# Attention and a channel MLP on one core: more unread products at the start, pair 1's keys loaded sooner and rounded by ACT, stores of u a slot sooner

### What is the reference?

```python
# batch 4, 8 heads, sequence 576, head size 64, d_model 512, rank 32
q_rot, k_rot = rotate(q), rotate(k)                  # rotary embedding
scores = q_rot @ k_rot.T / sqrt(64)
attn = exp(scores - max) / (sum + 1e-9)
x = attn @ v                                         # heads side by side: (4, 576, 512)
h = (x.T @ U) @ V                                    # mixing along the sequence, rank 32
u = x + h.T
out = u + relu(u @ w_ch1) @ w_ch2                    # 512 -> 2048 -> 512
```

### What does the change do?

There are nine unread products before the first scores in place of seven, and two more behind the scores of slot 1. SyncE issues the load of pair 1's keys directly behind that of its queries, ahead of the stacking of head 1. Pair 1 leaves `POOL_ROUNDS`: ACT rounds its queries in slot 3, its keys in slot 4 and its values in slot 6, and POOL takes both rests after both rotations. The stores of u stand one slot after their residual in place of two, and first in their slot.

```diff
-WARM_UP = 7
+WARM_UP, WARM_ON = 9, {1: 2}
-STACK, LOAD, LOAD_V, STORE_LAG = 5, 8, 4, 2
+STACK, LOAD, LOAD_V, STORE_LAG = 5, 8, 4, 1
-POOL_ROUNDS = range(1, 6)
+POOL_ROUNDS = range(2, 6)
+FIRST_ROUNDS = {3: 0, 4: 1}
 # SyncE
             sp.dma_start(raw[:, 1, :, 0], qk[1][:, :, 0]).then_inc(raw_loaded[1], 16)
+            sp.dma_start(raw[:, 1, :, 1], qk[1][:, :, 1]).then_inc(next_k, 16)
             sp.wait_ge(lo_split[1], 1)
             stack_k(sp, 0, 1)
-            sp.dma_start(raw[:, 1, :, 1], qk[1][:, :, 1]).then_inc(next_k, 16)
             sp.wait_ge(lo_split[0], 1)
             stack_q(sp, 0, 1)
             for n in range(SLOTS):
                 r, s = divmod(n, 2 * NT)
+                for b, what, t in mixes_of(n - STORE_LAG):
+                    if what == "residual":
+                        store_u(b, t)
                 if s == LOAD_V and 1 <= r and r + 1 < NPAIRS:
                     load_v(r + 1)
                 if s == STACK and r + 1 < NPAIRS:
...
                 if n == 0:
                     load(2)
-                for b, what, t in mixes_of(n - STORE_LAG):
-                    if what == "residual":
-                        store_u(b, t)
 # POOL
-                if s == SPLIT_Q + 1 and r not in POOL_ROUNDS:
+                if s == SPLIT_Q + 1 and r > 1 and r not in POOL_ROUNDS:
                     split_lo(r, 0)
-                if s == SPLIT_K + 1 and r not in POOL_ROUNDS:
+                if s == SPLIT_K + 1 and r > 1 and r not in POOL_ROUNDS:
                     split_lo(r, 1)
             prepare(1, ROPE_Q)
             prepare(1, ROPE_K)
+            split_lo(1, 0)
+            split_lo(1, 1)
             split_v(0)
 # ACT
                 if r + 1 < NPAIRS and r + 1 not in POOL_ROUNDS:
-                    if s == SPLIT_Q:
+                    if s == SPLIT_Q and r:
                         split_qk(r + 1, 0)
-                    if s == SPLIT_K:
+                    if s == SPLIT_K and r:
                         split_qk(r + 1, 1)
+                    if r == 0 and s in FIRST_ROUNDS:
+                        split_qk(1, FIRST_ROUNDS[s])
 # TensorE
+            def unread(count):
+                for _ in range(count):
+                    nc.tensor.matmul(ps[:, 7 * BANK:8 * BANK], hsum[:, 0:P], hsum[:, :], start=True, stop=True)
             pe.wait_ge(filled, 1)
-            for _ in range(WARM_UP):
-                nc.tensor.matmul(ps[:, 7 * BANK:8 * BANK], hsum[:, 0:P], hsum[:, :], start=True, stop=True)
+            unread(WARM_UP)
             for n in range(SLOTS):
                 if n < NTILES:
                     scores(n)
+                unread(WARM_ON.get(n, 0))
```

### What did one profiled run look like?

One profiled execution on the slowest core, in us unless ns is written; L12 is line 12 of the kernel. 1 busy time (PEld: TensorE's weight loads), 2 busy tenths in 40 slices (PEclk: granted clock), 3 DMA queues, 4 the chain that ended last, 5 costly groups with the idle time before them and its releaser, 6 DMA issues.

```text
span 747.0 us, 12334 instructions
## 1 busy us (share of the span) xinstructions
PE 712.3 (95%) x4306; PEld 643.4 (86%) x4306; DVE 405.1 (54%) x677; ACT 440.0 (59%) x948; POOL 464.9 (62%) x338
## 2 busy tenths in 40 slices
PE   8999986899999989999999999889999999999998
PEld 4888875899997879999999988888999889998986
DVE  4799997555557774444454566766565441112111
ACT  3788876676766656566656665666666343333341
POOL 3999865585768664764956867629423355656653
PEclk8899999999999999999999999999999999999999
DMA  7976685437474439347284383562523253434341
GB/s 191 238 223 186 176 248 133 164 105 200 130 236 137 146 98 280 118 154 234 85 233 163 106 223 110 153 184 83 152 72 113 81 193 128 167 130 169 127 169 72
DMA packets 73757, 117.84 MB, mean 158 GB/s; under 512 B 27040, under 2 KB 27168, under 8 KB 71904
## 3 DMA queue, kind: packets, MB, share of 16 engines
q1 hardware_dynamic: 73472, 116.68, 51.6%
q10 hardware_dynamic: 224, 0.36, 0.2%
HBM read 80.15 MB, written 9.44 MB: 120 GB/s over the span
## 4 chain that ended last, share of the span: by engine, by line
PE 76%; DVE 9%; ACT 7%; issue 6%; POOL 1%; DMA 1%; POOLq 0%; SPq 0%; ACTq 0%; DVEq 0%
PE ps L1146 25%; PE ps L1162 23%; PE ps L1045 8%; PE ps L1059 8%; PE ps L1080 6%; DVE negmax L875 3%; ACT prob L720 2%; PE ps L1017 1%; PE ps L1072 1%; ACT pth L731 1%; PE ps L1037 1%; ACT w2h L784 1%; DMA scratch_u<-xn 1%; ACT w1h L780 1%; DVE pth L888 1%
## 5 line engine op out<-in xcount | busy, mean ns | idle before, releaser
L657 POOL TENSOR_TENSOR w2l<-w2u,w2h 128x512 fp32r<-128x512 f32 x96 | 123.9, 1290 | 223.6 <-ACT w2h L784 223.6
L976 DVE SCALAR_TENSOR_TENSOR htl<-ps,hth 128x384 fp32r<-128x384 f32 x96 | 53.5, 557 | 184.5 <-ACT hth L791 184.0
L875 DVE TENSOR_REDUCE negmax<-ps 128x1 f32<-128x576 f32 (+1 forms) x160 | 120.2, 751 | 53.0 <-PE ps L1045 43.9
L720 ACT ACTIVATE prob<-ps,negmax 128x576 f32<-128x576 f32 (+1 forms) x160 | 117.9, 737 | 33.7 <-DVE negmax L875 32.6
L1146 PE MATMUL ps<-ub,w1h 128*128 128x384 f32 x384 | 132.9, 346 | 2.5 <-DVE utl L967 2.2
L731 ACT ACTIVATE pth<-ps 128x512 fp32r<-128x512 f32 (+1 forms) x156 | 87.5, 565 | 77.7 <-PE ps L1080 75.8
L1146 PE MATMUL ps<-ub,w1l 128*128 128x384 f32 x384 | 129.8, 338 | 0.0
L1146 PE MATMUL ps<-utl,w1h 128*128 128x384 f32 x384 | 129.6, 338 | 0.0
L651 POOL TENSOR_TENSOR w1l<-w1u,w1h 128x512 fp32r<-128x512 f32 x96 | 123.8, 1290 | 7.0 <-ACT w1h L780 7.0
L791 ACT ACTIVATE hth<-ps 128x384 fp32r<-128x384 f32 x96 | 47.0, 490 | 137.7 <-PE ps L1146 137.6
L1045 PE MATMUL ps<-stack 128*128 128x288 f32 x620 | 113.0, 304 | 9.5 <-ACT prob L720 9.3
(11 more groups left out here) (84 smaller groups left out, 1133.7 us busy)
## 6 DMA issues: line engine op xcount, KB each, us to landing
w1u<-in_w SPq DMA_DIRECT2D x96, 256.0 KB, 2.6
w2u<-in_w SPq DMA_DIRECT2D x96, 256.0 KB, 2.7
stack<-raw SPq DMA_DIRECT2D x60, 288.0 KB, 4.4
raw<-in_qk SPq DMA_DIRECT2D x14, 1152.0 KB, 5.6
stack<-raw SPq DMA_DIRECT2D x60, 144.0 KB, 3.9
v2u<-in_v SPq DMA_DIRECT2D x16, 320.0 KB, 3.9
ubu<-scratch_u SPq DMA_DIRECT2D x18, 256.0 KB, 3.6
out<-ubu SPq DMA_DIRECT2D x18, 256.0 KB, 3.2
```

The lines of the kernel that those rows point to most:

```text
L657: nc.gpsimd.tensor_tensor(w2l[:, at], w2u[:, at], w2h[:, at], ALU.subtract).then_inc(w2_lo, 1)
L720: nc.scalar.activation(tile_of(n, WT[t]).rearrange("p (c n) -> p c n", c=2), scores_of(n, WT[t]), ACT.Exp, bias=negmax[0:WT[t], t:t + 1], ...
L875: nc.vector.tensor_reduce(negmax[0:WT[t], t:t + 1], scores_of(n, WT[t]), AX.XY, ALU.max, negate=True).then_inc(maxed, 1)
```

### What were the times without the change?

| | us |
|---|---|
| median of three runs | 750.22 (749.95 to 750.39) |
| profiled execution, its own time | 748.85 |
| profiled execution, span of the trace | 747.0 |
| TensorE (PE) busy | 712.3 (95%) |
| DVE busy | 405.1 (54%) |
| ACT busy | 440.0 (59%) |
| POOL busy | 464.9 (62%) |
| mean granted TensorE clock | 0.989 |

### What did the forecast say?

In the first 27 us the bound was taken to be TensorE at its lower clock. Terms: +0.3 - 3 = -2.7 us, carried on; likeliest 747.5 us, 8 in 10 between 745.7 and 749.8; faster 0.73, same 0.19, slower 0.08.

### Faster or slower?

The kernel now needs 0.63% less time.

The changed kernel takes 744.40 us (median of 7 runs, 742.89 to 747.09), the kernel before 749.95 us beside it (747.40 to 750.55); the estimated ratio, which is not that of the two medians, is 0.9937, 95% interval 0.9916 to 0.9958. That is 4.7 us off, with an interval of 3.1 to 6.3. The likeliest time forecast was 747.5 us and the range ended at 745.7, so the kernel gained more than was forecast. The profiled execution took 745.13 us, above the median of its kernel; its span is 743.3 us, and its mean granted clock 0.998 against 0.989.

A forecast was written before the change was run, and what follows sets the result against it.

The forecast's parts named there:

- The clock: Before the first scores: two more unread products close TensorE's 1.90 us gap at no cost; clock stays at its upper level.
- The other side: At the start: clock falls anyway, two products take 3.8 us at its lower level, time 753 us; slower given 0.08.
- The two products behind the second score tile: They cost 1.88 us, about 1 us of it awaiting ACT; third tile at about 15.0 us against 14.74.
- What the start is worth: Nine groups up to 25 us halve from 10.3 to about 5.2 us; 3 us credited, net -2.7 us, carried on.
- Pair 1's keys on ACT: Keys loaded sooner, casts on ACT: POOL's last subtraction of pair 1 ends near 24 us against 26.24; stacks keep step.
- The stores: The moved stores add nothing: they only move ahead of loads that wait for later products.

The follow-up runs named there:

- the start alone: The changed kernel with STORE_LAG back at 2 and store_u back in its old place; 747.40 us (12 runs), ratio 0.9986.

### Why was the prediction right in direction and too small?

The main cause of the measured 4.5 to 4.7 us is two gains that lie far apart: about 2.2 to 2.5 us at the start, where TensorE's clock no longer falls, and about 2 us near 495 us, where DVE no longer waits for a store. These sizes come from traces: at tile 8's exponential the changed kernel leads by 2.52 us in one profiled execution and 2.38 in another, and between tiles 136 and 140 it wins another 2.3 us in both. Over whole runs, the stores' move alone took 0.9981 of the time before (0.9965 to 0.9997); all but the stores' move 0.9986 (0.9971 to 1.0001, not clear of noise); both 0.9937 and, measured again, 0.9940. Between executions with about equally many falls of the clock, the start is worth 1.9 to 2.6 us and the stores 1.3 to 2.2 us.

- **The clock.** The prediction had two more unread products fill the idle 1.90 us ahead of the first scores and hold the clock at its upper level. Right: the granted clock is 1.00 from 10 to 26 us, where it had been 0.50 from 14 to 22, and a score tile of head 0 takes 1.05 us in place of 1.80. The gap needn't close wholly: in a second profiled execution 0.73 us of it was left, and the clock held. The other side that the prediction gave, a clock that falls anyway and 753 us, did not come about.
- **The two products behind the second score tile.** Forecast: third tile at about 15.0 us, 0.3 us later than before. It began at 15.43, 0.7 us later than the 14.74 of before; 0.36 us of that stands already at the first scores (11.74 against 11.38). Whether these two products are needed to hold the clock is not shown, since no run leaves out them alone.
- **What the start is worth.** Forecast: 3 us less the delay, 2.7 us net, since exponentials and maxima take over as the bound. Right in kind: ACT is busy 4.00 of 4 us from 22 to 26 us. The lead is 2.52 us at tile 8 and is carried through more than 300 us, as forecast from TensorE being busy throughout later. Two executions with the old start differ by 0.51 us at that tile, so 2.52 and 2.7 can't be told apart.
- **Pair 1's keys on ACT.** Forecast: POOL is done with pair 1 near 24 us, so that nothing of the second pair holds up the sooner scores. It was done at 24.02. That this part was needed is shown: with the unread products alone the kernel took 747.88 us against 748.01, since TensorE then stood 1.60 us for the values' rest on POOL, and the clock fell behind that gap. With pair 1's part alone it took 748.70 us, a ratio of 1.0001, since TensorE at 0.50 of its clock was the bound. Neither half is worth anything measurable without the other. Whether it takes the sooner load, the rounding on ACT or both is not shown.
- **The stores: the step that failed.** "The stores add nothing: they only move ahead of loads that wait for later products." That looked at what stands behind a store in SyncE's order, and not at who waits for it to land. DVE's first product of the fourth batch's mixing overwrites the buffer that the third batch's stores read; in the kernel before it waited 2.33 us for the last of them, and TensorE 2.1 us behind it. With the stores moved alone, and the start that of before, that wait was gone and 2.3 us were won between tiles 136 and 140; with everything else and the old stores it was there again, 2.03 us. The term was set at 0; it is 2.3 us in the traces and 1.4 us (0.2 to 2.6) over the runs with the stores moved alone. Taking 2 us off the 747.5 forecast gives 745.5 us, near the 744.4 measured.
- **Which half of the stores' move.** One slot sooner in the old place took 0.9944 of the time before and had no wait either: the slot is what removes the wait. Its median, 745.03 us, is 1.9 us above the changed kernel's beside it, at a lower mean clock, so what the place adds stays open.

The row that says it was in the trace of the kernel before, among DVE's waits over the whole span:

```profile
DVE xn L934 <- DMA scratch_u<-xn: 2.3, 1, 2.3
```

The rows under the prediction come from the first 28 us and from one stretch at 360 to 420 us; none is from near 495 us. On the order of transfers, the Trainium skill (DMA: Bandwidth & Descriptors, section "Two DMAs through the same engine are not ordered") says that the ordering a kernel author has is the completion semaphore, and that descriptors of one queue of one DMA engine start in order but are pipelined. On the first the trace agrees: DVE's product began at 496.84, 5.5 us after its store was issued at 491.31, and not with the issue. The second no run here shows.

What stays open: the start alone gained 1.05 us over its 12 runs, against 2.2 us at the start of its trace. Its profiled execution, 2.1 us below that of before, doesn't show the shortfall. Its runs had a lower mean clock than the changed kernel's (0.9957 against 0.9974), which fits more falls of the clock later on; whether that kernel has them more often, or drew more of them in 12 runs, isn't settled.

### What carries over to other kernels?

A transfer that is moved has two sides: what stands behind it in its queue, and who waits on its completion, also for overwriting its source; look up the second among the waits of the whole span, by the name of the tile, before calling the move free. A gap closed ahead of a clock that falls is worth something only if the next gap doesn't come at once: here the unread products paid only together with the work that took POOL's rest out of TensorE's way. And where parts of a change act at places hundreds of microseconds apart, follow one event from tile to tile through both traces, and look for each step in the lead in a second pair of traces: the 2.3 us at the store came back in every one without the wait, while a step of 1.3 us near 131 us was a fall of the clock that one execution had and another hadn't.

### What did the runs show of the hardware that I had not expected?

The clock fell after short idle times. In the kernel before it was 1.00 up to 10 us, and fell after TensorE had stood 1.90 us; with the unread products alone it fell after 1.60 us. In the changed kernel 1.19 us of idleness ahead of 23.91 us brought no fall. Between executions of one kernel the mean granted clock varies, 0.993 to 1.000 in the changed kernel, and the time with it: 743.08 us (median of 3 runs at 1.000) and 746.41 us (2 runs at 0.995) in one set of runs. Such falls follow the same short waits in some executions only, as in the stretch from 128 to 133 us. Below are, first for the changed kernel's trace and then for the one with the stores as before, the wait and the stretch. The waits are alike, 1.68 and 1.67 us; the clock is 0.66 and 1.00. The kernel before, with the same wait of 1.68 us, fell as well (0.83), and the execution that didn't fall gained 1.3 us on it there:

```profile
129.34 0.66 PE L1154 MATMUL ps<-ub,w1h 128*128 128x384 f32 x1 [1.68 <-DVE utl L972]
128.00:133.00 5.00, 3.66 (x12) 3.55 (x13) 2.64 (x4) 2.42 (x5) 1.91 (x2) 0.66 0.96 224
```

```profile
129.65 0.41 PE L1154 MATMUL ps<-ub,w1h 128*128 128x384 f32 x1 [1.67 <-DVE utl L972]
128.00:133.00 5.00, 3.35 (x22) 3.30 (x23) 3.04 (x6) 3.43 (x8) 2.22 (x2) 1.00 0.63 166
```
